# Negating gate columns once in advance, and loading the fourth slot's rows ahead of the padding stores

**Trace summary.** How to read it: one execution, slowest core, us unless ns; L and a number is a source line. 1 busy time by engine, 2 the same in 40 slices (tenths; PEclk the granted TensorE clock), 3 DMA queues, 4 the chain that set the end, 5 groups by cost and what they waited for, 6 DMA issues and landing times.

```text
span 619.6 us, 10691 instructions
## 1 busy us (share of the span) xinstructions
PE 595.1 (96%) x3210; PEld 482.9 (78%) x3211; DVE 366.8 (59%) x852; ACT 290.5 (47%) x590; POOL 102.3 (17%) x203
## 2 busy tenths in 40 slices
PE   8989999987999999999899999999999999999995
PEld 6767666865888888888787888888888888888884
DVE  6778888884454644556515611188577777775320
ACT  3878878545455645656435422254323322331321
POOL 6334343620000010001300511000200000000102
PEclk9999999999999999999899999999999999999998
DMA  7999899567458557655940411201221112100011
GB/s 231 250 329 268 210 275 265 190 221 282 176 176 305 181 185 252 209 201 184 365 170 28 137 35 35 68 2 34 103 68 36 35 34 69 34 1 0 31 38 69
DMA packets 39175, 89.52 MB, mean 144 GB/s; under 512 B 3296, under 2 KB 14688, under 8 KB 38752
## 3 DMA queue, kind: packets, MB, share of 16 engines
q0 software_dynamic: 13552, 55.09, 25.5%
q1 hardware_dynamic: 25584, 33.94, 19.1%
HBM read 71.66 MB, written 17.36 MB: 144 GB/s over the span
## 4 chain that ended last, share of the span: by engine, by line
PE 75%; DVE 8%; DMA 6%; ACT 4%; issue 3%; SPq 1%; POOL 1%; ACTq 0%; POOLq 0%; DVEq 0%
PE wide L936 18%; PE wide L716 8%; PE wide L718 8%; PE wide L717 8%; PE bank L716 8%; PE bank L718 7%; PE bank L717 7%; DVE score L1352 3%; DMA k_sb<-k_in 2%; ACT prob L1031 2%; DMA x_sorted<-zeros 2%; PE wide L818 2%; DMA raw<-wab_in 2%; DMA slot_x<-x_sorted 1%; PE wide L755 1%
## 5 line engine op out<-in xcount | busy, mean ns | idle before, releaser
L936 PE MATMUL wide<-x_op,w_op 128*128 128x512 f32 x504 | 118.1, 389 | 0.0
L936 PEld LDWEIGHTS wide<-x_op,w_op 128*128 128x128 f32 x504 | 94.6, 188 | 19.6
L1437 DVE TENSOR_TENSOR wbuf<-raw,wbuf 128x2048 f32 (+1 forms) x36 | 80.9, 2288 | 35.4 <-ACT wbuf L1054 35.4
L1054 ACT ACTIVATE wbuf<-raw 128x2048 f32 (+1 forms) x36 | 67.0, 1907 | 18.0 <-issue 7.7
L1173 ACT ACTIVATE prod_s<-prod 128x512 fp32r<-128x512 f32 x24 | 15.3, 637 | 92.6 <-DVE prod L1637 74.0
L1031 ACT ACTIVATE prob<-score,negmax 128x256 f32<-128x256 f32 x96 | 47.8, 501 | 21.2 <-DVE negmax L1352 21.2
L716 PE MATMUL wide<-wbuf,slot_xT 128*128 (+1 forms) x128 | 52.2, 408 | 3.5 <-DVE slot_xT L1445 2.2
L716 PE MATMUL bank<-wbuf,slot_hT 128*128 (+1 forms) x128 | 52.6, 411 | 0.9 <-DVE slot_hT L1480 0.5
L1450 DVE TENSOR_TENSOR slot_hT<-wide,slot_hT 128x1024 fp32r<-128x1024 f32 x15 | 18.4, 1224 | 58.4 <-ACT slot_hT L1076 58.4
L718 PE MATMUL wide<-wbuf,slot_xT 128*128 (+1 forms) x128 | 50.6, 396 | 0.0
L718 PE MATMUL bank<-wbuf,slot_hT 128*128 (+1 forms) x128 | 50.6, 395 | 0.0
(11 more groups left out here) (230 smaller groups left out, 1263.7 us busy)
## 6 DMA issues: line engine op xcount, KB each, us to landing
raw<-w_in POOLq DMA_DIRECT2D x12, 2048.0 KB, 9.4
raw<-w_in POOLq DMA_DIRECT2D x16, 512.0 KB, 6.5
raw<-wab_in POOLq DMA_DIRECT2D x3, 2048.0 KB, 9.9
w_raw<-wab_in SPq DMA_DIRECT2D x12, 512.0 KB, 3.5
k_sb<-k_in SPq DMA_DIRECT2D x12, 448.0 KB, 6.4
slot_x<-x_sorted SPq DMA_DIRECT2D x17, 257.0 KB, 2.8
y_sorted<-slot_y SPq DMA_DIRECT2D x16, 257.0 KB, 6.2
y_sorted<-zeros SPq DMA_DIRECT2D x12, 257.0 KB, 5.2
```

Source lines behind the costliest of these rows:

```text
L936: last = nc.tensor.matmul(bank, w[left], t[right], start=fresh and not (k or left or right), stop=done and k == 1 and left == 1, skip_grou ...
L1054: nc.scalar.activation(dst, src if len(dst.shape) == 2 else src.unsqueeze(1), ACT.Copy).then_inc(s_hi[m], 1)
L1437: last = V.tensor_tensor(low[..., o:o + PART], src if len(hi.shape) == 2 else src.unsqueeze(1), hi, ALU.subtract)
```

**Starting point.**

- median of 3 runs: 618.72 us (616.41 to 620.65)
- the profiled execution: 621.26 us, span 619.6 us
- PE busy: 595.1 us (96%)
- DVE busy: 366.8 us (59%)
- ACT busy: 290.5 us (47%)
- POOL busy: 102.3 us (17%)
- chain that ended last: PE 75%, DVE 8%, DMA 6%, ACT 4%
- in that chain: DMA x_sorted<-zeros 2%, DMA slot_x<-x_sorted 1%

**Reference program.**

```python
def _moe_ref(x, w_gate, w_output_gate, w1, w2) -> np.ndarray:
    N, D = x.shape
    logits = x @ w_gate
    e_idx = np.argmax(logits, axis=1)
    logits_s = logits - logits.max(-1, keepdims=True)
    probs = np.exp(logits_s)
    probs /= probs.sum(-1, keepdims=True) + 1e-09
    gate_w = probs[np.arange(N), e_idx]
    eom = 1.0 / (1.0 + np.exp(-(x @ w_output_gate)))
    out = np.zeros((N, D), dtype=np.float32)
    for e in range(E):
        mask = e_idx == e
        h = np.maximum(x[mask] @ w1[e], 0.0)
        ye = h @ w2[e]
        out[mask] = gate_w[mask, None] * eom[mask, e, None] * ye
    return out.astype(np.float32)

def reference(**kwargs):
    attn_out = _attn_ref(**attn_kwargs)
    x = np.ascontiguousarray(attn_out.transpose(0, 2, 1, 3)).reshape(B * S, H * D)
    x = _moe_ref(x=x, **moe_kwargs)
    a = x @ w_a
    b = x @ w_b
    return (a * b @ w_out).astype(np.float32)
```

**Patch.** The columns of the output gate in the gates' operand are multiplied by -1 once, by GpSimd, so their logits arrive negated and the per-tile multiplication on VectorE is gone; logits and differences lie in one array, heads, that ScalarE reads. EARLY_SLOTS goes from 3 to 4: ten blocks of 128 zero rows are stored in advance in place of six, seven of them at steps of the first tiles and three behind the placing of tiles 0 and 1, each counted on a semaphore of the block's number within its region. SyncE issues the load of the fourth slot (number 3) before the four padding stores, waits until it has landed, stores slot 0's result, and pads then.

```diff
--- before.py
+++ after.py
@@ -48,7 +48,7 @@
 
 MAX_SLOTS = (NTOK + P - 1 - E) // P + E
 CLOSED = 9
-EARLY_SLOTS = 3
+EARLY_SLOTS = 4
 SLOTS = MAX_SLOTS + 2
 REGION = NTOK + P
 ROW = DM + 2
@@ -139,9 +139,8 @@
         lower_r = at("lower_r", [P, P], F32R, misc + 41 * KB)
         ones_r = at("ones_r", [P, P], F32R, misc + 42 * KB)
 
-        logit = at("logit", [P, 2, 2 * E], F32, misc + 7 * KB)
+        heads = at("heads", [P, 2, 3, E], F32, misc + 7 * KB + 608)
         top = at("top", [P, 8], F32, misc + 7 * KB + 128)
-        pre = at("pre", [P, 2, 2, E], F32, misc + 7 * KB + 192)
         cand = at("cand", [P, E], F32, misc + 7 * KB + 320)
         chosen = at("chosen", [P, 2, E], F32R, misc + 7 * KB + 448)
         chosen_sum = at("chosen_sum", [P, 2, E], F32R, misc + 7 * KB + 512)
@@ -226,7 +225,7 @@
         s_count = sem("counts_made")
         s_padi = sem("regions_ends_named")
         s_fill = sem("slots_filled")
-        s_blank = sem("first_rows_blank")
+        s_blank = [sem(f"rows_of_slot{i}_blank") for i in range(EARLY_SLOTS)]
         s_closed = sem("first_slot_counted")
         s_gap = sem("gap_made")
         s_skip = sem("gap_counted")
@@ -477,18 +476,17 @@
             sp.wait_ge(s_tag, 1)
             load_slot(2, slot_x, s_sx)
             n = sp.value_load(table[0:1, 2 * SLOTS:2 * SLOTS + 1], min_val=E, max_val=MAX_SLOTS)
+            sp.wait_ge(s_tag, 3)
+            load_slot(3, slot_x, s_sx)
             sp.wait_ge(s_padi, 1)
-            pad_rows(sp, EARLY_SLOTS)
             sp.wait_ge(s_sx1, 16)
-            sp.wait_ge(s_sx, 32)
+            sp.wait_ge(s_sx, 48)
+            sp.wait_ge(s_yc, 1)
+            store_slot(0)
             for e in range(EARLY_SLOTS):
                 pad_rows(sp, e)
             for e in range(E):
                 sp.wait_ge(s_pads[e], 16)
-            sp.wait_ge(s_tag, 3)
-            load_slot(3, slot_x, s_sx)
-            sp.wait_ge(s_yc, 1)
-            store_slot(0)
             with sp.Fori(2, MAX_SLOTS) as s:
                 with sp.If(s < n):
                     with sp.If(s + 1 < n):
@@ -579,16 +577,23 @@
                                src[:, i * k:(i + 1) * k, :]).then_inc(s_raw[n % 2], 16)
 
 
+            pool.wait_ge(s_gates, 16)
+            by_head = wg[:].rearrange("p c (x g e) -> p c x g e", x=2, g=2)[:, :, :, 1, :]
+            G.tensor_scalar(by_head, by_head, -1.0, None, ALU.mult).then_inc(s_gates, 1)
             pool.wait_ge(s_qk[0], 48)
             pool.wait_ge(s_v[0], 48)
-            early_rows = [e * REGION + i * P for e in range(EARLY_SLOTS) for i in range(EARLY_SLOTS - e)]
+            def blank(e, i):
+
+                row = e * REGION + i * P
+                pool.dma_start(x_sorted[row:row + P, :], zeros[:]).then_inc(s_blank[i], 16)
+
             pool.wait_ge(s_const, 6)
             for j in range(1, 12):
                 pool.wait_ge(s_qkdone, j)
-                if j in (1, 2, 3, 6, 7, 8):
-                    row = early_rows[(1, 2, 3, 6, 7, 8).index(j)]
-                    pool.dma_start(x_sorted[row:row + P, :], zeros[:]).then_inc(s_blank, 16)
-                for i in {9: (0,), 10: (1,), 11: (2, 3)}.get(j, ()):
+                for e, i in {1: ((0, 0),), 2: ((1, 0),), 3: ((2, 0),), 6: ((3, 0),), 7: ((0, 1),), 8: ((1, 1),),
+                             9: ((2, 1),)}.get(j, ()):
+                    blank(e, i)
+                for i in {10: (0, 1), 11: (2, 3)}.get(j, ()):
                     load_quarter(0, i)
 
 
@@ -637,8 +642,10 @@
                         pool.wait_ge(s_first_lo[n - 2], FIRST_PARTS)
                     load_quarter(n, i)
                 place(t, t % 2)
-                if t == 0:
-                    pool.wait_ge(s_blank, 16 * EARLY_SLOTS * (EARLY_SLOTS + 1) // 2)
+                for e, i in {0: ((0, 2), (1, 2)), 1: ((0, 3),)}.get(t, ()):
+                    blank(e, i)
+                if t < EARLY_SLOTS:
+                    pool.wait_ge(s_blank[t], 16 * (EARLY_SLOTS - t))
             send(T - 1, 1)
             pool.wait_ge(s_padi, 1)
             for e in range(E // 2, E):
@@ -806,7 +813,7 @@
                     t = tile_at(j, LAG_LOGIT, first, tail)
                     if t is not None:
                         if first:
-                            pe.wait_ge(s_gates, 16)
+                            pe.wait_ge(s_gates, 17)
                         pe.wait_ge(s_oc1, 2 * it + t + 1)
                         for k in range(KD):
                             nc.tensor.transpose(o_ps[t % 2][:, k * P:(k + 1) * P], oT[:, k, :], ident[:])
@@ -1034,7 +1041,7 @@
                     t = tile_at(j, LAG_REXP, first, tail)
                     if t is not None:
                         act.wait_ge(s_pick, 5 * (2 * it + t) + 2)
-                        nc.scalar.activation(facts[:, t % 2, 0:3:2, :], pre[:, t % 2], ACT.Exp).then_inc(s_rexp, 1)
+                        nc.scalar.activation(facts[:, t % 2, 0:3:2, :], heads[:, t % 2, 1:3, :], ACT.Exp).then_inc(s_rexp, 1)
                     for i in range(4):
                         part = None if tail or j != HIGH_AT[i] else first_part(it, i)
                         if part is not None:
@@ -1289,21 +1296,20 @@
 
             def add_heads(tt, par):
                 dve.wait_ge(s_lgc, 2 * tt + 1)
-                V.tensor_reduce(out=logit[:, par, :], in_=scaled[:].rearrange("p h e -> p e h"),
+                V.tensor_reduce(out=heads[:, par, 0:2, :].rearrange("p x e -> p (x e)"), in_=scaled[:].rearrange("p h e -> p e h"),
                                 axis=AX.X, op=ALU.add).then_inc(s_lgc, 1)
 
             def find_maximum(tt, par):
                 dve.wait_ge(s_lgc, 2 * tt + 2)
-                V.tensor_reduce(out=top[:, 0:1], in_=logit[:, par, 0:E], axis=AX.X, op=ALU.max).then_inc(s_pick, 1)
-                V.tensor_scalar(pre[:, par, 0, :], logit[:, par, E:2 * E], -1.0, None, ALU.mult)
+                V.tensor_reduce(out=top[:, 0:1], in_=heads[:, par, 0, :], axis=AX.X, op=ALU.max).then_inc(s_pick, 1)
 
             def subtract_maximum(tt, par):
                 dve.wait_ge(s_pick, 5 * tt + 1)
-                V.tensor_scalar(pre[:, par, 1, :], logit[:, par, 0:E], top[:, 0:1], None, ALU.subtract).then_inc(s_pick, 1)
+                V.tensor_scalar(heads[:, par, 2, :], heads[:, par, 0, :], top[:, 0:1], None, ALU.subtract).then_inc(s_pick, 1)
 
             def rank_zeros(tt, par):
                 dve.wait_ge(s_pick, 5 * tt + 2)
-                V.scalar_tensor_tensor(cand[:], pre[:, par, 1, :], 0.0, c_rank[:], ALU.is_equal, ALU.mult).then_inc(s_pick, 1)
+                V.scalar_tensor_tensor(cand[:], heads[:, par, 2, :], 0.0, c_rank[:], ALU.is_equal, ALU.mult).then_inc(s_pick, 1)
 
             def find_first(tt, par):
                 dve.wait_ge(s_pick, 5 * tt + 3)
```

**Estimate beforehand.** The prediction took TensorE, busy for 96% of the span, to set the path from the fourth slot to the end. It summed 618.7 - 4.9 (fourth slot) + 1.0 (fifth slot's wait) = 614.8 us, range 611.8 to 619.0.

**Outcome.** The kernel now needs 1.8% more time.

The changed kernel took 629.34 us (median of 4 runs, 628.56 to 630.85) against 618.06 us before; the ratio is 1.0183, 95% interval 1.0157 to 1.021. It is 11.3 us slower, where 614.8 us was predicted, and lies above the whole stated range.

What follows compares the result with a forecast made beforehand.

Steps and rivals of the forecast that it cites:

- four more zero stores make the DMA queues a little busier and cost 0 to 1 us: Attention stage: six zero stores become ten, making GpSimd and the DMA queues a little busier, a loss of 0 to 1 us.
- behind the moved load the padding takes some 5 us, so the fifth slot's wait is 0 to 1.5 us: Fifth slot's load: waits for padding taking about half of 9.62 us; TensorE waits 0 to 1.5 us, taken as 1 us.
- its way to the slower side: Fifth slot: padding takes 9.62 us again, TensorE idles 6 us with low clock; with busier attention stage, about 621 us.
- The gain at the fourth slot: Fourth slot's load, issued some 5 us sooner, ends 3.2 us of TensorE idling and 1.7 us of low clock: 4.9 us.
- the multiplication by -1 filled a wait and gives back 0 to 1 us: Attention stage: VectorE's twelve multiplications ran while the subtraction waited for the maximum, so removing them gains 0 to 1 us.

**Why the prediction was wrong.**

**Main cause.** The change lost 11.3 us in the median (618.06 to 629.34) in two places, both shown by runs. The three late zero stores went out while the DMA engines were full and made a load of keys, and TensorE behind it, late; and the padding, now behind the moved load, made the fifth slot's load late. Measured by parts, the zero stores alone cost 6.3 us (624.61 against 618.27), the moved load alone 4.1 us (622.38), and the gates alone made no difference (617.89, interval of the ratio 0.9966 to 1.0014); the sum is 10.1 us. By profiles, against the second one of the kernel before (of an execution of 616.95 us), the changed kernel reached the second slot's transposition 6.3 us later (135.60 against 129.33) and took 5.2 us more from there to the sixth's (49.21 against 44.05), and the rest was alike (441.9 and 441.8): 11.4 us. Against the first profile of the kernel before, of an execution of 621.26 us, the two are 4.5 and 2.4 us. A part of the loss is low clock: TensorE's busy time times the missing share of the clock, over the four 4 us windows behind the two waits (from 40, 44, 168 and 172 us), gives as an estimate 0.4 + 2.0 + 0.8 + 1.4 = 4.6 us. The forecast was a gain of 3.9 us; of the 15.2 us between it and the loss, the stores make 6.3 and the moved load 8.0 (3.9 gained by the forecast, 4.1 lost when measured alone).

**The step that failed first in the kernel's time: four more zero stores make the DMA queues a little busier and cost 0 to 1 us.** They cost 6.3 us. The term was put down without asking whether the DMA engines had room. They had none: the windows of the kernel before show a DMA share of 1.04 from 28 to 40 us and 1.09 from 40 to 44 us, and its chain there ran through a load of keys that took 12.10 us. Three stores of 257 KB, issued between 29.6 and 38.3 us, stretched that load to 14.26 us in the change and 15.67 us in the run of the stores alone; TensorE waited 2.59 and 4.56 us for it and then had half the clock. With three late stores of one row each, at the same places of GpSimd's program, the attention stage was as long as before (second slot at 131.10 us, where profiles with the attention stage of before have 129.33 to 131.80) and the whole kernel took 623.31 us, 6.0 us less than the changed one. So the cause is their traffic, and neither GpSimd's time nor the shifted weight loads. The Trainium skill, page DMA: Bandwidth & Descriptors, section Rules for kernel authors, says that transfers issued from different engines all run on the same 16 DMA engines and interleave; the traces agree, since stores issued by GpSimd made a load of SyncE's 2.2 to 3.6 us longer.

**The second step that failed: behind the moved load the padding takes some 5 us, so the fifth slot's wait is 0 to 1.5 us.** It was 4.75 us, and 4.16 us with the load moved alone. The last padding store took 7.77 and 7.37 us where half of 9.62 was estimated, on the ground that two weight loads were out of the way; the next one was not: GpSimd issued it at 155.03 and at 150.46 us, between the first padding store and the last one's landing. The moved load took 7 us, not the 5.33 us read off its old place, and SyncE waits for it before it pads, with the store of slot 0's result in between, so the padding began some 3 us later than forecast (at 149.76 us, in the profile of the moved load alone, against near 147). The step to a low clock was left out as well: it was granted 0.50 and 0.65 in the 8 us from 168 us on. The prediction had this very course as its way to the slower side, at 621 us; the moved load alone took 622.38. Issuing the fifth slot's load ahead of the wait for the padding brought its wait from 4.16 to 1.07 us and the kernel to 616.98 us, 5.4 us less, which shows that the wait for the padding in SyncE's program, not the moved load's own traffic, made most of the fifth slot's wait.

**The gain at the fourth slot, 3.2 us of waiting + 1.7 us of low clock = 4.9 us.** The mechanism was right: the moved load left 0.27 us of the fourth slot's wait. The size was not. Both numbers came from a profiled execution that took 621.26 us, 2.5 us above the median of 618.72 us from which the sum started. A second profile, of an execution of 616.95 us, shows 2.14 us of waiting and the full clock, and so does one with the gates alone changed (617.25 us, a wait of 2.35 us). An execution near the median thus held about 2 us to gain, which these profiles show and no timed comparison does. Of that, the 1.07 us that the fifth slot waits with both loads ahead of the wait for the padding is given back: the kernel then took 616.98 us against 617.98, a difference that its interval (0.9963 to 1.0006) does not tell from none.

**The gates.** The step that the multiplication by -1 filled a wait and gives back 0 to 1 us held: taken away alone, it changed nothing that the runs resolve (617.89 against 618.27 us). That it ran while the next operation waited for the maximum anyway is read from the trace and not tested by itself.

That the losses add nearly fully fits their places, 80 us or more apart, with TensorE busy between. The 1.2 us that are missing in the sum of the three parts are less than the spread of one kernel's runs, and no run tells them apart.

**What to carry to other kernels.**

Before a transfer is called free, look at the DMA share of the windows in which it will run and at what else is in flight there: at a share of 1.04 the bytes were paid here by the load that TensorE waited for next. When a load is moved ahead of a block of transfers, follow the queue's program to the next load behind that block and put the new times on all of them, with durations from equally full windows. Read the size of a wait from an execution near the median: when the profiled one is above it, part of what it shows is its own.

**What the runs showed of the hardware.**

After a nearly equal wait for the keys near 40 us, the granted clock sometimes fell and sometimes did not. In the first profile of the kernel before the wait was 0.66 us and the clock stayed at 1.00; with the fourth slot's load moved alone it was 0.80 us, and with both loads ahead of the wait for the padding 0.52 us, and the windows behind it read, in this order:

```profile
40.00:42.00 2.00, 2.00 (x20) 1.53 (x20) 1.49 (x9) 1.09 (x4) 0.68 (x1) 0.60 1.13 348
```
```profile
40.00:44.00 4.00, 3.65 (x25) 2.34 (x26) 1.89 (x10) 1.34 (x6) 1.20 (x2) 0.66 1.05 350
```

The same is seen in a stretch that no edit here touches. Between 260 and 330 us TensorE waits 1.8 to 2.0 us for VectorE's slot_xT in every profile. In six of the eight the granted clock of these 70 us is 0.98, as in the second profile of the kernel before:

```profile
260.00:330.00 70.00, 67.56 (x324) 55.53 (x323) 31.31 (x23) 34.65 (x45) 9.50 (x9) 0.98 0.56 201
```

and in two it is 1.00, as with both loads ahead of the wait for the padding:

```profile
260.00:330.00 70.00, 67.56 (x333) 55.84 (x332) 33.15 (x24) 35.47 (x46) 8.40 (x9) 1.00 0.59 209
```

That is 0.02 x 70 = 1.4 us. These two (that one, and the ten zero stores alone) spent 440.2 and 440.3 us behind the sixth slot's transposition, where the others spent 441.7 to 442.0. So waits of 0.52 and 0.80 us were followed by a low clock and waits of 0.64, 0.66 and 2.14 us were not, and in the untouched stretch equal waits of 1.8 us went with either; a time can differ by 1 to 2 us by it without a change to the stretch. In 27 timed executions of the kernel before, between 615.82 and 621.82 us, the mean granted clock of each is on record: 0.999 and 0.998 in the two fastest, 0.991, 0.991 and 0.989 in the three slowest, with a correlation of -0.73 between time and clock. As an estimate, a clock 0.01 lower over 616 us is 6 us, so the clock can make most of this spread, which is not shown to be its only cause; what sets it from one execution to the next stays open.
